# Attention and token router in one kernel: seven output row buffers, a router with all its input tiles in memory, the first expert's split on other engines

## The chip, the cores and the metric

The kernel runs on one core of one Trainium2 chip. The metric is device time in microseconds (us) of one execution; lower is better. The kernel before took 998.89 us (median of 3 runs, 995.35 to 1001.09).

## The reference

```python
# 1 attention: batch 4, 8 heads, 576 positions, head size 64, stride 32
scores = q @ k.T / 8
#   heads 0-3 see the last 32 positions; heads 4-7 see earlier positions with the same pos % 32
attn = softmax(masked scores) @ v            # -> x (2304 tokens, 512)
# 2 mixture of experts: 8 experts, 512 -> 1024 -> 512, one expert per token
logits = x @ w_gate;  e_idx = argmax(logits)
gate_w = softmax(logits)[e_idx];  eom = sigmoid(x @ w_output_gate)
out[mask] = gate_w * eom[:, e] * (relu(x[mask] @ w1[e]) @ w2[e])
# 3 RMS norm and gated MLP, 512 -> 1536 -> 512
xn = x / rms * rms_g
y = (silu(xn @ w_gate) * (xn @ w_val)) @ w_out
```

All of it is float32. The kernel multiplies in fp32r and splits each operand into a high part (rounded to fp32r) and a low part (the rest), so that three products stand for one.

## The kernel before

The code gives every engine (PE, DVE, ACT, POOL, and SP for transfers) its own stream in a fixed order; the streams meet only at semaphores. Five stages follow each other.

**Attention.** 4 batches of 14 units (6 of 96 local query rows, 8 of 72 strided ones), 56 in all. For a unit PE transposes q and k (L1240), makes scores (L1254, L1264), transposes the probabilities (L1274) and multiplies by v (L1286). DVE takes the row maximum (L897), copies the transposed probabilities (L905) and normalises (L914, L917, L922) into a row buffer `x_out`; POOL stores that buffer to DRAM as `x_rows` (L532). There are two such buffers, so `normalise` waits for the store of two units earlier (`x_stored`). PE's product of the next unit waits for `normalise` (`attn_copied`). In the last batch DVE also splits two 128x2048 chunks of expert 0's `w1` in four halves (`early_split`, L947 and L949), after units 47 to 50.

**Router.** The 18 token tiles (128x512) are read back by SP into six buffers `x_g`, transposed by PE (L1331) into three PSUM banks, copied by ACT as the high part (L707), subtracted by DVE as the low part (L958). Three tiles are a group; its logits are 8 matmuls (L1343), copied by ACT (L714). PE transposes one tile ahead of the logits: after the logits of a group only one tile of the next group has been transposed. After all 6 groups PE turns the logits back in 18 small transposes (L1374).

**Routing.** DVE alone finds the expert of each token and its place (L1027 to L1082, in a chain), with three small stretches of PE work; `slot_tok` (L1082) lists the tokens of the 25 slots of 128 tokens. DVE then makes the tables of the slots and the token scales (L1084 to L1104) and splits the chunks 2 and 3 of expert 0 and the four chunks of expert 1 (L988, L991).

**Experts.** For each slot POOL gathers rows (L568), PE transposes them (L1397), ACT copies them twice (L742 high part, L743 raw), POOL subtracts (L575), PE multiplies `up` (L1418) and `down` (L1434), POOL makes the low part of h (L584), and DVE splits the next expert's weights (L988, L991).

**Gated MLP.** 6 passes over 384 tokens (L1511, L1529).

## Time and profile before

| | |
|---|---|
| median of 3 runs | 998.89 us (995.35 to 1001.09) |
| the profiled execution's own time, its span | 997.99 us, 996.4 us |
| PE busy, weight loads | 935.6 us (94%), 819.0 us (82%) |
| DVE, ACT, POOL busy | 453.2, 326.2, 234.5 us |
| attention, to the last product with v | 0 to 146.8 us |
| router, to the last small transpose | 146.8 to 172.9 us |
| routing, to `slot_tok` | 172.9 to 186.2 us |
| first `up` matmul, second slot's `up` | 195.8 us, 207.4 us |
| experts and gated MLP | to 996.4 us |

The profile names a group of instructions by its line, engine and tiles. The granted clock of PE stands as a share of full speed: 1.00 is 2.4 GHz, 0.50 is 1.2 GHz. A bracket at a row's end tells how long the engine stood idle before it and what ended that.

### The profile page before, as it was taken

How to read it: one execution, taken by the hardware profiler on the slowest of the kernel's cores; microseconds unless marked ns; L12 is line 12 of the kernel's file. 1: busy time of each engine (PE TensorE's matmuls, PEld its weight loads, DVE VectorE, ACT ScalarE, POOL GpSimd, SP SyncE). 2: the span in 40 equal slices, each digit the busy share in tenths (PEclk: the TensorE clock that was granted, in tenths of full speed). 3: DMA queues.
4: the chain of work that ended last, by engine and by line, in shares of the span. 5: the costliest groups of instructions: out<-in, count | busy, mean ns of one | idle time of the engine just before them, and what ended most of it. 6: DMA issues, size and time to landing. Idle time of an engine off the chain costs nothing.

```text
span 996.4 us, 17076 instructions
## 1 busy us (share of the span) xinstructions
PE 935.6 (94%) x5584; PEld 819.0 (82%) x5585; DVE 453.2 (45%) x758; ACT 326.2 (33%) x767; POOL 234.5 (24%) x294
## 2 busy tenths in 40 slices
PE   9999986289999999999958999999999999999998
PEld 6788764178888888888847999999999999999997
DVE  5588764962462466627015533333333333332322
ACT  5466534044444444444422222121211211221111
POOL 2233320254654655546321000000000000000000
PEclk9699959599999999999987999999999999999999
DMA  7576763281542545517113001001001000000000
GB/s 170 126 178 167 208 201 116 66 325 47 207 156 102 206 158 206 184 46 233 47 40 130 1 22 43 1 22 43 0 21 42 0 21 19 23 0 0 33 1 33
DMA packets 94404, 90.72 MB, mean 91 GB/s; under 512 B 65088, under 2 KB 65536, under 8 KB 94368
## 3 DMA queue, kind: packets, MB, share of 16 engines
q1 hardware_dynamic: 84640, 67.68, 22.2%
q0 software_dynamic: 6128, 16.01, 5.1%
q10 hardware_dynamic: 3600, 6.57, 1.7%
q8 instruction: 21, 0.34, 0.1%
q14 instruction: 15, 0.12, 0.0%
HBM read 74.23 MB, written 16.00 MB: 91 GB/s over the span
## 4 chain that ended last, share of the span: by engine, by line
PE 89%; DVE 5%; DMA 3%; issue 1%; ACT 1%; POOL 0%; ACTq 0%; DVEq 0%; POOLq 0%
PE ps L1511 30%; PE ps L1529 15%; PE ps L1434 14%; PE ps L1418 13%; PE ps L1286 3%; PE ps L1264 3%; PE ps L1446 2%; PE ps L1274 2%; PE ps L1240 2%; DMA x_rows<-x_out 2%; PE ps L1397 1%; PE ps L1254 1%; PE ps L1343 1%; PE ps L1488 1%; DVE arena L991 1%
## 5 line engine op out<-in xcount | busy, mean ns | idle before, releaser
L1511 PE MATMUL ps<-n_t,arena 128*128 (+1 forms) x1728 | 314.7, 337 | 1.4 <-DVE n_t L1159 1.4
L1511 PEld LDWEIGHTS ps<-n_t,arena 128*128 128x128 f32 x1728 | 304.9, 189 | 8.2 <-DVE n_t L1159 1.8
L1529 PE MATMUL ps<-arena,u_split 128*128 128x512 f32 x648 | 164.0, 397 | 0.9 <-DVE u_split L1172 0.9
L1418 PE MATMUL ps<-arena,x_t 128*128 x600 | 144.4, 397 | 6.2 <-POOL x_t L575 3.4
L1434 PE MATMUL ps<-arena,h_t 128*128 x600 | 145.3, 396 | 3.5 <-POOL h_t L584 3.5
L988 DVE CAST arena<-stage 128x2048 fp32r<-128x2048 f32 x39 | 65.9, 1691 | 171.8 <-PE ps L1434 168.6
L1529 PEld LDWEIGHTS ps<-arena,u_split 128*128 128x128 f32 x648 | 119.7, 188 | 24.2 <-ACT u_split L839 1.3
L1418 PEld LDWEIGHTS ps<-arena,x_t 128*128 128x128 f32 x600 | 112.1, 190 | 29.0 <-issue 6.8
L1434 PEld LDWEIGHTS ps<-arena,h_t 128*128 128x128 f32 x600 | 110.6, 188 | 28.8 <-issue 6.5
L1165 DVE TENSOR_TENSOR act_u<-act_u,ps 128x384 f32<-128x384 f32 x72 | 39.8, 553 | 184.5 <-ACT act_u L828 184.5
L584 POOL TENSOR_TENSOR h_t<-h_raw_t,h_t 128x512 fp32r<-128x512 f32 x50 | 87.3, 1748 | 128.3 <-ACT h_raw_t L764 127.9
L991 DVE TENSOR_TENSOR arena<-stage,arena 128x2048 fp32r<-128x2048 f32 x39 | 101.4, 2599 | 1.3
L828 ACT ACTIVATE act_u<-ps 128x384 f32<-128x384 f32 x72 | 35.3, 491 | 194.7 <-PE ps L1511 194.7
L621 POOL COPY y_ids<-dest 128x1 uint32 (+1 forms) x19 | 3.4, 182 | 283.5 <-PE ps L1488 281.4
L839 ACT ACTIVATE u_split<-act_u 128x384 fp32r<-128x384 f32 x72 | 37.8, 525 | 98.2 <-DVE act_u L1167 98.2
L1172 DVE TENSOR_TENSOR u_split<-act_u,u_split 128x384 fp32r<-128x384 f32 x72 | 40.2, 558 | 46.4 <-ACT u_split L839 46.4
L676 ACT ACTIVATE probs<-ps,neg_max 72x72 f32<-72x72 f32 (+1 forms) x224 | 56.6, 334 | 3.7 <-POOL neg_max L541 3.7
L772 ACT ACTIVATE ps<-ps 128x512 f32<-128x512 f32 x25 | 14.6, 582 | 113.5 <-PE ps L1434 113.5
L751 ACT ACTIVATE h_raw<-ps 128x512 f32<-128x512 f32 x50 | 30.7, 613 | 58.8 <-PE ps L1418 58.8
L532 POOL DMA_DIRECT2D x_rows<-x_out x56 | 29.5, 527 | 82.6 <-DVE x_out L922 76.3
L1159 DVE TENSOR_TENSOR n_t<-ps,n_t 128x512 fp32r<-128x512 f32 x18 | 12.4, 691 | 63.3 <-ACT n_t L819 63.3
L1167 DVE TENSOR_TENSOR act_u<-act_u,ps 128x384 f32<-128x384 f32 x72 | 39.9, 553 | 2.5
(164 smaller groups left out, 896.3 us busy)
## 6 DMA issues: line engine op xcount, KB each, us to landing
stage<-in_moe_w_dram SPq DMA_DIRECT2D x30, 1024.0 KB, 5.2
y_slots<-y_out ACTq DMA_DIRECT2D x25, 256.5 KB, 2.7
x_g<-x_rows SPq DMA_DIRECT2D x18, 256.0 KB, 3.2
out_dram<-o_buf SPq DMA_DIRECT2D x18, 256.0 KB, 2.0
v_local<-in_v_dram SPq DMA_DIRECT2D x24, 128.0 KB, 2.7
stage<-in_moe_w_gate_dram SPq DMA_DIRECT2D x3, 1024.0 KB
stage<-in_moe_w_val_dram SPq DMA_DIRECT2D x3, 1024.0 KB, 5.0
stage<-in_moe_w_out_dram SPq DMA_DIRECT2D x3, 1024.0 KB, 5.0
```

The source lines that it names most:

```text
L584: pool.tensor_tensor(h_t[:, 1, rows, :], h_raw_t[:, rows, :], h_t[:, 0, rows, :].bitcast(FP32), ALU.subtract).then_inc(h_low, 1)
L676: last = act.activation(probs[0:nq, j % 2, ch, 0:nk], ps[0:nq, 2 + 2 * (j % 2) + ch // 2, at:at + nk], ACT.Exp, bias=neg_max[0:nq, j % 2, ...
L839: act.activation(u_split[:, j % 2, 0, :], act_u[:, j % 2, :], ACT.Copy).then_inc(u_high, 1)
L988: dve.tensor_copy(high, stage[:, place, :]).then_inc(high_ready, 1)
L991: dve.tensor_tensor(low, stage[:, place, :], high.bitcast(FP32), ALU.subtract)\
L1165: dve.tensor_tensor(act_u[:, r, :], act_u[:, r, :], ps[:, r, 0:MT], ALU.mult).then_inc(gated, 1)
L1167: dve.tensor_tensor(act_u[:, r, :], act_u[:, r, :], ps[:, 2 + r, 0:MT], ALU.mult).then_inc(u_ready, 1)
L1172: dve.tensor_tensor(u_split[:, r, 1, :], act_u[:, r, :], u_split[:, r, 0, :].bitcast(FP32), ALU.subtract).then_inc(u_low, 1)
L1418: last = mm_(ps[:, f, :], x_t[:, pa, cc, :], arena[:, bass.ds(off + col, 512)], start=cc == 0 and n == 0, stop=cc == KD - 1 and n == 2)
L1434: last = mm_(ps[:, 6, :], h_t[:, pa, cc, :], arena[:, bass.ds(off + col, 512)], start=cc == 0 and n == 0, stop=cc == KF - 1 and n == 2)
L1511: last = mm_(ps[:, 2 * n + j % 2, 0:MT], arena[:, col:col + P], rows, start=cc == 0 and i == 0, stop=cc == KD - 1 and i == 2)
L1529: last = mm_(ps[:, 4 + t, :], u_split[:, j % 2, pa, t * P:(t + 1) * P], arena[:, at + pb * CH:at + pb * CH + 512], start=j == 0 and i == 0 ...
```

## The change

1. `x_out` has 7 buffers (`XO`) with a semaphore each; `normalise` waits for the store of seven units earlier, and not at all in the first units.
2. `early_split` is gone from DVE. ACT makes the four high parts (`early_high_part`, 128x1024 each) inside the router, one before each of the first four `copy_logits`; POOL makes the four low parts (`early_low_part`) after its last store.
3. The 18 tiles of x each have a place of their own; SP loads 9 of them as soon as the first two batches are stored, 4 more after the third and 5 after the last, all ahead of the chunks 2 and 3 of expert 0.
4. The router is written out without loops. Its transposes use four PSUM banks and run three tiles ahead; the small transposes of a group's logits follow one group later.
5. The first half of the routing (up to `r_g`) is done in two halves of 9 tiles, each after its own `logits_ready`.
6. POOL makes the first part of `id_parts`, ACT the second; PE's matmuls with them wait per three tiles.
7. Slot 0: ACT copies only the high part, DVE subtracts straight from PSUM (`x0_low`). DVE splits chunk 2 ahead of that and chunk 3 behind the token scales.

```diff
+XO = 7
-        x_out = w("x_out", [P, 2, HL * DH])
+        x_out = w("x_out", [P, XO, HL * DH])
-        XG_BANK = [0, 1, 4]
+        XG_BANK = [0, 1, 4, 5]
...
@@ SP
-            rows_stored(2)
-            for t in range(2 * MTT):
-                load_x(t)
+            for batches, tiles in ((2, range(0, 2 * S // P)), (3, range(2 * S // P, 3 * S // P)),
+                                   (B, range(3 * S // P, NT))):
+                rows_stored(batches)
+                for t in tiles:
+                    load_x(t)
             for ch in range(2, EC):
                 expert_chunk(ONE(0), ch, ch, before=ch - 1)
-            for t in range(2 * MTT, NT):
-                if t == 2 * MTT:
-                    rows_stored(3)
-                if t == 3 * S // P:
-                    rows_stored(B)
-                load_x(t)
...
@@ POOL, after the last store
+            def early_low_part(half):
+                ch, first = divmod(half, 2)
+                n = CH // 2
+                at = ch * CH + first * n
+                pool.wait_ge(early_high, half + 1)
+                low = pool.tensor_tensor(arena[:, at + PART:at + PART + n], stage[:, 2 + ch, first * n:(first + 1) * n],
+                                         arena[:, at:at + n].bitcast(FP32), ALU.subtract)
+                if first:
+                    low.then_inc(chunks_ready, 1)
+
+            for half in range(4):
+                early_low_part(half)
...
+            pool.wait_ge(in_slot_ready, 1)
+            pool.tensor_tensor(id_parts[:, :, 0, :], in_slot[:, :, :],
+                               t_edge[:, :].unsqueeze(2).to_broadcast([P, NT, SLOTS]), ALU.mult).then_inc(parts_ready, 1)
             pool.wait_ge(slots_known, 1)
...
-            x_low_part(0)
@@ ACT
+            for k in range(MTT):
+                copy_high_x(k)
+            for g in range(NM):
+                for k in range((g + 1) * MTT, min((g + 2) * MTT, NT)):
+                    copy_high_x(k)
+                if g < 4:
+                    early_high_part(g)
+                copy_logits(g)
...
+            def copy_first_xT():
+
+                act.wait_ge(x_tr_ready, 1)
+                src = ps[:, 2, :].rearrange("p (c t) -> p c t", c=KD)
+                act.activation(x_t[:, 0, :, :], src, ACT.Copy).then_inc(x_copied, 1)
...
@@ DVE
-                if not (isinstance(n, int) and n < 2):
-
-                    dve.wait_ge(x_stored[r], stores_before(j, n))
-                dve.tensor_tensor(x_out[0:nq, r, :].rearrange("p (h d) -> p h d", h=HL), heads[:, :, 0:DH],
+                if b_off is not None:
+
+                    dve.wait_ge(x_stored[j % XO], b_off * (16 * UNITS // XO) + j // XO * 16)
+                dve.tensor_tensor(x_out[0:nq, j % XO, :].rearrange("p (h d) -> p h d", h=HL), heads[:, :, 0:DH],
...
-                if n in EARLY_SPLITS:
-                    early_split(EARLY_SPLITS.index(n))
...
-            dve.wait_ge(logits_ready, 1)
...
+            for half in range(2):
+                at, n = half * (NT // 2), NT // 2
+                now = slice(at, at + n)
+                wide = lambda ap: ap.unsqueeze(2).to_broadcast([P, n, E])
+                dve.wait_ge(logits_ready, half + 1)
...
-            dve.tensor_tensor(id_parts[:, :, 0, :], in_slot[:, :, :], in_slots(t_edge[:, :]), ALU.mult)
-            dve.tensor_scalar(id_parts[:, :, 1, :], in_slot[:, :, :], own_no[:, 0:1], None, ALU.mult)
...
@@ PE
+            for g in range(NM):
+                for k in range((g + 1) * MTT, min((g + 2) * MTT, NT)):
+                    transpose_x(k)
+                logits(g)
+                if g == 1:
+
+                    pe.wait_ge(attn_copied, NU)
+                if g:
+                    transpose_logits(g - 1)
+            transpose_logits(NM - 1)
```

PE's stream where attention ends and the router begins, before (L1286 is the product with v, L1331 the transposes of x, L1343 the logits; four transposes are one tile):

```order
L1286 MATMUL ps<-v_class,probs_t 72x65 x4
L1331 MATMUL ps<-ident,x_g 128x128 x4
L1286 MATMUL ps<-v_class,probs_t 72x65 x4
L1331 MATMUL ps<-ident,x_g 128x128 x12
L1343 MATMUL ps<-xg_t,gates_split 32x384 x8
L1331 MATMUL ps<-ident,x_g 128x128 x12
L1343 MATMUL ps<-xg_t,gates_split 32x384 x8
```

The same place with the change (L1295 is the product with v, L1339 the transposes of x, L1351 the logits, L1360 their small transposes):

```order
L1295 MATMUL ps<-v_class,probs_t 72x65 x4
L1339 MATMUL ps<-ident,x_g_93 128x128 x4
L1339 MATMUL ps<-ident,x_g_94 128x128 x4
L1339 MATMUL ps<-ident,x_g_95 128x128 x4
L1295 MATMUL ps<-v_class,probs_t 72x65 x4
L1339 MATMUL ps<-ident,x_g_96 128x128 x4
L1339 MATMUL ps<-ident,x_g_97 128x128 x4
L1339 MATMUL ps<-ident,x_g_98 128x128 x4
L1351 MATMUL ps<-xg_t,gates_split 32x384 x8
L1339 MATMUL ps<-ident,x_g_100 128x128 x4
L1339 MATMUL ps<-ident,x_g_101 128x128 x4
L1339 MATMUL ps<-ident,x_g_102 128x128 x4
```

Three tiles now stand ahead of the last product with v, and six ahead of the first logits, where it was one and four.

DVE's stream behind the slot tables, before (L1093 is the last table, L1096 to L1104 the token scales, L988 and L991 a chunk's split):

```order
L1093 TENSOR_SCALAR tab_off<-r_odd 1x25
L1096 TENSOR_REDUCE r_sum<-r_exp 128x18
...
L1104 TENSOR_TENSOR scale_sq<-scale_sq,tok_scale 128x18
L988 CAST arena<-stage 128x2048
L991 TENSOR_TENSOR arena<-stage,arena 128x2048
L988 CAST arena<-stage 128x2048
L991 TENSOR_TENSOR arena<-stage,arena 128x2048
```

And with the change (L1096 is the last table, L998 and L1001 a chunk's split, L1105 slot 0's low part):

```order
L1096 TENSOR_SCALAR tab_off<-r_odd 1x25
L998 CAST arena<-stage 128x2048
L1001 TENSOR_TENSOR arena<-stage,arena 128x2048
L1105 TENSOR_TENSOR x_t<-ps,x_t 128x512
L1109 TENSOR_REDUCE r_sum<-r_exp 128x18
...
L1117 TENSOR_TENSOR scale_sq<-scale_sq,tok_scale 128x18
L998 CAST arena<-stage 128x2048
L1001 TENSOR_TENSOR arena<-stage,arena 128x2048
```

Chunk 2's split and slot 0's low part have moved in front of the token scales, and chunk 3's split stays behind them.

POOL's stream behind the stores of attention, before (L532 a store, L568 a gather of rows, L575 the low part of x):

```order
L532 DMA x_rows<-x_out 72x256 x4
L568 DMA x_in<-x_rows,slot_tok 128x512 x2
L564 COPY ids_now<-slot_tok 128x1 x2
L575 TENSOR_TENSOR x_t<-x_raw_t,x_t 128x512
L568 DMA x_in<-x_rows,ids_now 128x512
```

And with the change (L533 a store, L606 the early low parts, L616 the part of `id_parts`, L569 a gather):

```order
L533 DMA x_rows<-x_out 72x256 x4
L606 TENSOR_TENSOR arena<-stage,arena 128x1024 x4
L616 TENSOR_TENSOR id_parts<-in_slot,t_edge 128x18x25
L569 DMA x_in<-x_rows,slot_tok 128x512 x2
L565 COPY ids_now<-slot_tok 128x1 x2
```

Four low parts and `id_parts` now stand in POOL's queue ahead of the gather that starts the experts.

## Rows read from the trace of the kernel before

**Rows 1.** Busy time and granted clock by stretch; the columns stand in the first row.

```profile
core 0: us, PE busy (x) PEld busy (x) DVE busy (x) ACT busy (x) POOL busy (x), PEclk, DMA share, GB/s
32.00:36.00 4.00, 4.00 (x36) 3.49 (x36) 2.29 (x8) 1.55 (x7) 0.75 (x2) 0.50 0.46 114
128.00:134.00 6.00, 5.88 (x49) 4.72 (x49) 5.83 (x14) 2.68 (x10) 0.99 (x4) 0.50 0.96 334
208.00:996.00 788.00, 766.78 (x3907) 681.38 (x3905) 306.03 (x364) 229.79 (x448) 179.79 (x153) 0.99 0.21 72
```

**Rows 2.** Timeline, PE: products with v of units 5, 19, 31, 38, 45, 54, 55.

```profile
25.06 0.86 PE L1286 MATMUL ps<-v_local,probs_t 128*96 128x65 f32 x8
...
62.09 0.86 PE L1286 MATMUL ps<-v_local,probs_t 128*96 128x65 f32 x8
...
86.85 0.86 PE L1286 MATMUL ps<-v_local,probs_t 128*96 128x65 f32 x8
...
99.82 0.68 PE L1286 MATMUL ps<-v_class,probs_t 128*72 128x65 f32 x8
...
115.53 0.82 PE L1286 MATMUL ps<-v_local,probs_t 128*96 128x65 f32 x8
...
143.38 1.20 PE L1286 MATMUL ps<-v_class,probs_t 128*72 128x65 f32 x8 [0.53 <-DVE x_out L922]
...
145.58 1.20 PE L1286 MATMUL ps<-v_class,probs_t 128*72 128x65 f32 x8 [0.15 <-DVE x_out L922]
```

**Rows 3.** Timeline, DVE: normalising waits for a store.

```profile
27.85 0.42 DVE L922 TENSOR_TENSOR x_out<-ps,rinv 96x256 f32<-96x256 f32 x1 [1.53 <-DMA x_rows<-x_out]
...
140.61 0.42 DVE L922 TENSOR_TENSOR x_out<-ps,rinv 72x256 f32<-72x256 f32 x1 [2.36 <-DMA x_rows<-x_out]
```

**Rows 4.** Timeline of the router and the first routing steps.

```profile
149.89 1.58 PE L1343 MATMUL ps<-xg_t,gates_split 128*32 128x384 f32 x8 [0.88 <-DVE xg_t L958]
151.32 1.47 PE L1331 MATMUL ps<-ident,x_g 128*128 128x128 f32 x12
151.51 0.48 ACT L714 ACTIVATE lg_t<-ps 32x384 f32<-32x384 f32 x1 [1.87 <-PE ps L1343]
152.58 1.89 DVE L958 TENSOR_TENSOR xg_t<-ps,xg_t 128x512 fp32r<-128x512 f32 x3 [2.15 <-ACT xg_t L707]
...
170.07 1.59 PE L1343 MATMUL ps<-xg_t,gates_split 128*32 128x384 f32 x8 [1.57 <-DVE xg_t L958]
171.59 1.30 PE L1374 MATMUL ps<-ident,lg_t 32*128 32x32 f32 x18
...
175.34 0.31 DVE L1039 TENSOR_TENSOR r_hot<-r_cand,r_best 128x144 bf16<-128x144 f32 x1
```

**Rows 5.** Timeline from the slot numbers to the last slot table.

```profile
181.21 0.63 DVE L1074 TENSOR_TENSOR id_parts<-in_slot,t_edge 128x450 bf16<-128x450 f32 x1
...
182.12 3.01 DVE L1077 TENSOR_SCALAR in_row<-row_no,r_lo 128x128 bf16<-128x128 bf16 x18
...
185.19 0.56 PE L1386 MATMUL ps<-id_parts,in_row 128*128 128x50 bf16 x9 [0.91 <-DVE in_row L1077]
...
186.00 0.18 DVE L1082 TENSOR_TENSOR slot_tok<-id_high,ps 128x25 uint32<-128x25 f32 x1
...
187.73 0.41 DVE L1093 TENSOR_SCALAR tab_off<-r_odd 1x25 int32<-1x25 f32 x1
```

**Rows 6.** Timeline of the first slot's start, and a later low part.

```profile
192.50 0.60 ACT L742 ACTIVATE x_t<-ps 128x512 fp32r<-128x512 f32 x1 [15.93 <-PE ps L1397]
...
193.67 1.87 POOL L575 TENSOR_TENSOR x_t<-x_raw_t,x_t 128x512 fp32r<-128x512 f32 x1 [3.89 <-ACT x_raw_t L743]
194.46 3.23 DVE L991 TENSOR_TENSOR arena<-stage,arena 128x2048 fp32r<-128x2048 f32 x1
...
195.78 7.49 PE L1418 MATMUL ps<-arena,x_t 128*128 x24 [3.40 <-POOL x_t L575]
...
212.84 1.29 POOL L584 TENSOR_TENSOR h_t<-h_raw_t,h_t 128x512 fp32r<-128x512 f32 x1
```

More of the change, by code:

```diff
@@ L256, in build @@
         attn_copied = sem("attn_copied")
-        x_stored = [sem(f"x_stored{i}") for i in range(2)]
-        x_loaded = [sem(f"x_loaded{i}") for i in range(2 * MTT)]
+        x_stored = [sem(f"x_stored{i}") for i in range(XO)]
+        x_loaded = [sem(f"x_loaded{i}") for i in range(NT)]
         gates_ready = sem("gates_ready")
@@ L709, in copy_high_x, with copy_logits @@
                                ACT.Copy).then_inc(xg_high_copied, 1)
[L711 removed]
+            def copy_logits(g):
                 act.wait_ge(lg_t_ready, g + 1)
[L713 to L721 removed]
@@ L723, in _, with early_high_part @@
-            copy_high_x(0, 0)
-            router_step(0)
-            with act.Fori(1, NM // 2 - 1) as i:
-                router_step(i * 2)
-            router_step(NM - 2, last=True)
-            act.wait_ge(rel_ready, 1)
+                act.activation(lg_t[:, g * MT:(g + 1) * MT], ps[0:4 * E, 2 + g % 2, 0:MT], ACT.Copy)\
+                   .then_inc(lg_t_copied, 1)
+            def early_high_part(half):
+                ch, first = divmod(half, 2)
+                n = CH // 2
+                at = ch * CH + first * n
+                if first:
+                    act.wait_ge(stage_loaded[2 + ch], 16)
+                else:
+                    act.wait_ge(early_loaded[ch], 16)
+                act.activation(arena[:, at:at + n], stage[:, 2 + ch, first * n:(first + 1) * n], ACT.Copy)\
+                   .then_inc(early_high, 1)
@@ L731, in _ @@
             act.activation(r_gexp[:, :], r_gsel[:, :], ACT.Exp, scale=-1.0).then_inc(gexp_ready, 1)
+            act.wait_ge(in_slot_ready, 1)
+            act.activation(id_parts[:, :, 1, :], in_slot[:, :, :], ACT.Copy, scale=own_no[:, 0:1])\
+               .then_inc(parts_ready, 1)
             def copy_xT(s, ring):
@@ L999, in split_expert @@
                           arena[:, at:at + CH], arena[:, at + PART:at + PART + CH])
-            def router_step(g0, last=False):
-                for tt in range(2 * MTT):
-                    if tt + 1 < 2 * MTT or not last:
-                        copy_low_x(g0, tt + 1)
-            copy_low_x(0, 0)
-            router_step(0)
-            with dve.Fori(1, NM // 2 - 1) as i:
-                router_step(i * 2)
-            router_step(NM - 2, last=True)
+            for k in range(NT):
+                copy_low_x(k)
             steps = [0]
@@ L1093, in _, with split_chunk @@
             dve.tensor_scalar(tab_off[0:1, :], r_odd[0:1, :], float(EXPERT), None, ALU.mult).then_inc(routed, 2)
+            def split_chunk(ch):
+                at = ch * CH
+                split(ch, ch, 2, arena[:, at:at + CH], arena[:, at + PART:at + PART + CH])
+            dve.wait_ge(chunks_ready, 2)
+            split_chunk(2)
+            dve.wait_ge(x_copied, 1)
+            dve.tensor_tensor(x_t[:, 1, :, :], ps[:, 2, :].rearrange("p (c t) -> p c t", c=KD),
+                              x_t[:, 0, :, :].bitcast(FP32), ALU.subtract).then_inc(x0_low, 1)
             dve.wait_ge(exp_ready, 1)
@@ L1104, in _ @@
             dve.tensor_tensor(scale_sq[:, :], scale_sq[:, :], tok_scale[:, :], ALU.mult).then_inc(routed, 1)
-            for ch in range(2, EC):
-                at = ch * CH
-                split(ch, ch, 2, arena[:, at:at + CH], arena[:, at + PART:at + PART + CH])
+            split_chunk(3)
             split_expert(1, 1)
@@ L1342, in logits, with transpose_logits @@
                     for part in range(2):
-                        last = mm_(ps[0:4 * E, 2 + gr, 0:MT], gates_split[:, cc, :, :].rearrange("p a e -> p (a e)"),
-                                   xg_t[:, gr, part, cc, :], start=cc == 0 and part == 0,
+                        last = mm_(ps[0:4 * E, 2 + g % 2, 0:MT], gates_split[:, cc, :, :].rearrange("p a e -> p (a e)"),
+                                   xg_t[:, g % 2, part, cc, :], start=cc == 0 and part == 0,
                                    stop=cc == KD - 1 and part == 1)
                 last.then_inc(lg_t_ready, 1)
-            def router_step(g0, last=False):
-                for tt in range(2 * MTT):
-                    if tt + 1 < 2 * MTT:
-                        transpose_x(g0, tt + 1)
-                    elif not last:
-                        transpose_x(g0 + 2, 0)
-                    if tt % MTT == MTT - 1:
-                        logits(g0 + tt // MTT, tt // MTT)
+            def transpose_logits(g):
+                pe.wait_ge(lg_t_copied, g + 1)
+                for t in range(g * MTT, (g + 1) * MTT):
+                    bank, at = divmod(t, NT // 2)
+                    last = nc.tensor.transpose(ps[:, 6 + bank, at * 4 * E:(at + 1) * 4 * E],
+                                               lg_t[:, t * P:(t + 1) * P], ident[0:4 * E, 0:4 * E])
+                if (g + 1) % (NM // 2) == 0:
+                    last.then_inc(logits_ready, 1)
             pe.wait_ge(cst_act, 1)
@@ L1409, in up @@
                 pe.wait_ge(chunks_ready, e * EC + EC // 2)
[L1410 removed]
+                if isinstance(s, int) and s == 0:
+                    pe.wait_ge(x0_low, 1)
+                else:
+                    pe.wait_ge(x_low, s)
                 if not (isinstance(s, int) and s == 0):
```

176 lines of the change are left out of this document (73 added, 103 removed).

## The prediction

> **What bounds the kernel now.** I read the busy time by stretch first. From 208 us to the end PE is busy 766.78 of 788.00 us at clock 0.99 [rows 1]; the change adds and removes nothing on PE there, so those 788 us stay, and whatever is won must be won before the second slot. Then I read the timeline of PE and DVE up to there. Attention at its good pace is bound by PE: a period of 14 units, from unit 31 to unit 45, takes 28.68 us (115.53 - 86.85). From unit 5 to unit 19 the same 14 units take 37.03 us (62.09 - 25.06), and the last ten, 45 to 55, take 30.05 [rows 2]. In both bad places DVE's normalising sits idle for the store of two units earlier, 1.53 us at 27.85 and 2.36 us at 140.61 [rows 3], PE waits behind it, and afterwards the granted clock reads 0.50, half of 2.4 GHz: at 32 to 36 us, and at 128 to 134 us [rows 1]. So the price of a stall is mostly the slow clock that follows: a product with v takes 1.20 us there against 0.68 us for the same shape [rows 2]. Between 120 and 132 us DVE also carries the four early splits, and at 128 to 134 us it is busy 5.83 of 6.00 us [rows 1]. In the router PE waits for DVE's low parts ahead of each logits (0.88 and 1.57 us [rows 4]); in the routing everything waits for DVE's chain.
>
> **Part 1, first batch.** With seven buffers the wait of 1.53 us has to outlast seven units, about 13 us, so it is gone, and with it the idle time that I take to have pulled the clock down. Then units 5 to 19 run at the steady period: 37.03 - 28.68 = 8.3 us gained. Bounds: 1.5 us if the clock falls all the same, 8.3 otherwise. I take 8.3, since in the steady batches no other wait slows PE.
>
> **Part 2, last batch.** Units 45 to 52 then take what 31 to 38 took, 99.82 - 86.85 = 12.97 us. For 53 to 55 there is no next batch to feed. Their step was 145.58 - 143.38 = 2.20 us with a product of 1.20 us [rows 2], hence 1.00 us of DVE and handing over; at full clock it is 0.68 + 1.00 = 1.68, and I take 1.8 for the rest of PE's work: 5.4 us. Three tiles are now transposed ahead of the last product: 1.47 us [rows 4] beside DVE's 1.00, 0.5 us late. Sum 18.9 against 30.05: 11.1 us gained. This holds if both the store waits and the splits go; stores at a time when SP loads 13 tiles (3.4 MB) may take longer, but seven buffers give about 12 us, while DVE's wait in this batch added only 2.36 us to the two units that two buffers cover. Low end: if the clock is down again, a unit takes the 2.20 us above plus some 0.3 for q's and k's transposes and the scores, 2.5 by my estimate; ten of them 25, a gain of 5 us.
>
> **Part 3, router to the hot mask.** Before: from the last product at 145.58 to the mask's end at 175.34 + 0.31 is 30.07 us [rows 2, 4]. Now: last normalise ends 0.68 + 1.00 = 1.7 us after the product starts; DVE's three low parts 1.89 us; first logits at 3.6. A group costs PE 1.47 (transposes) + 1.59 (logits) + 3/18 of 1.30 = 0.22 (small transposes), 3.28 us instead of 4.04 (five periods, 149.89 to 170.07). ACT has per group three copies (three times 0.60 at most, [rows 6]), 0.48 and a high part of 128x1024; the latter I bound by 0.60 us below and 1.2 us above (twice 512 columns), and take 1.1: 3.4 us at most, level with PE, so it may cost 0.1 per group and no more while copies overlap. DVE has 1.89. The last gap holds no transposes of x: 1.81 us. So the last logits start at 3.6 + 4 x 3.28 + 1.81 = 18.5; then 1.59, the copy 0.48, the small transposes 0.22 and three hand-overs of 0.04: 20.9. The first half of the routing lies in DVE's wait for these. The second half: seven steps took 175.65 - 172.89 = 2.76 us at full width [rows 4]; half as much data leaves them between 1.4 and 2.8; I take 2.0. End 22.9 (30.07 before): 7.1 gained, rounded to 7.0. Of the tiles, 13 are asked for from unit 49 on, some 11 us before the first is needed; the last five can be read only after the last store, and are needed from about 12 us after the last product.
>
> **Part 4, list of tokens.** DVE loses the two operations between 181.21 and 182.12, 0.91 us; PE's remaining matmuls behind the last mask go from nine, 0.56 us, to three, 0.2 [rows 5]: at most 1.27 us. POOL's part of 450 columns lies beside the 18 masks (3.01 us): 450/512 of a clean 1.29 us [rows 6] is 1.1 us by my estimate. But POOL and DVE get in each other's way: chunk 3's low part on DVE took 3.23 us, started at 194.46 while POOL's L575 was running until 193.67 + 1.87 = 195.54 [rows 6]. If the masks lose the whole 1.1 us, 0.1 us is left; I take 0.7. The Trainium skill ("SBUF — State Buffer", Who interferes with whom) says that DVE and GpSimd share a port pair, taken for a whole instruction by a DVE operation in a two-port mode or with two inputs in SBUF, the other waiting. That speaks against this part: by that rule the gain here is 0.1 us, by the rows without it 1.2.
>
> **Part 5, slot 0.** The path was: high copy ends 193.10, raw copy until 193.67, POOL 1.87 us [rows 6]. Now DVE's subtract of one tile, 1.89 / 3 = 0.63 us [rows 4], follows the high copy: 0.57 + 1.87 - 0.63 = 1.8 us gained. What must be done ahead of it on DVE: the tables, 188.14 - 186.18 = 1.96 us [rows 5], and chunk 2's split: L991's 3.23 us [rows 6], less if POOL leaves it alone (0.63 us per 512 columns [rows 4] gives 2.5 for 2048), and a cast of the same columns that I put at half of it. That is 5.7 to 6.8 us from `slot_tok`, while the copy ends 193.10 - 186.18 = 6.9 us after it: covered, with 0.1 to 1.2 us to spare. Chunk 2's load waits for POOL's second low part, over 15 us earlier. Should the split come out longer, each us of it costs one; the low end is 0. Chunk 3 and expert 1 are split later than before but `down` of slot 0 comes some 17 us after the first `up`; that is covered.
>
> **Sum.** 8.3 + 11.1 + 7.0 + 0.7 + 1.8 = 28.9 us. The profiled execution took 997.99 us, 0.9 below the median of the runs shown, so I forecast 969.0 us.
>
> **The rivals.**
> - *The clock falls again* in one of the two batches, because another wait (a late load with SP's early halves and 13 tiles in the queues, or DVE) makes PE idle. For it speaks that the DMA engines are 0.96 busy at 128 to 134 us [rows 1]; against it, that the steady batches never dip. It costs 8.3 - 1.5 = 6.8 us in the first or 11.1 - 5 = 6.1 in the last: 975.5.
> - *POOL's low parts hold DVE up in the router.* Each is 1024 columns, twice 1.29 us, 2.6. The rows show two-input operations stretched; the router's subtract has one input in PSUM, for which no row here shows it. If each blocks DVE fully: 4 x (2.6 - (3.28 - 1.89)) = 4.8 us, and 0.6 of part 4: 974.5.
> - *Nothing of the clock comes back* (it fell for another reason than the store waits): part 1 gives 1.5, part 2 some 5: 969.0 + 6.8 + 6.1 = 982.
> - *Slower:* POOL's queue. `id_parts` and the first gather stand behind four low parts. These begin about 5 us after the last product (logits at 3.6 follow ACT's sixth copy), and `in_slot` is ready at about 22.9 + (181.21 - 175.65) = 28.5. So a low part may take (28.5 - 5) / 4 = 5.9 us before it costs anything, then 4 us for each further us. To eat the 28.9 us it must take 13.1 us, five times the 2.6 above. Beyond 14.4 the kernel is slower by over 0.5%: 1003.
>
> **How the numbers follow.** Forecast 0.62, own range 963 to 973; clock once 0.16; POOL against DVE 0.12; no clock back 0.06; slower 0.02; a mixed case within 0.5% 0.02. For eight in ten the range takes the likeliest and the two rivals beside it: 962 to 979. Half a per cent, 5 us, is about what a measurement of this kernel can tell from no change; all cases but the last two are faster by more: faster 0.96, same 0.02, slower 0.02.
>
> **What the profile after would show.** Unit 5 to unit 19 in 28.7 us, and clock 1.00 from 10 us to the end of the router; no `normalise` that waits for a store; the last product with v at about 126 us; logits 3.3 us apart; hot mask 23 us after the last product; list of tokens about 10 us later; first `up` near 167 us. The prediction is wrong if the clock reads 0.50 in attention, if logits stay 4 us apart, if `id_parts` ends behind the masks, or if PE gets new waits after the second slot's `up`.

## The result, and the profile after

The changed kernel takes 969.58 us (median of 4 runs, 968.71 to 970.38), the kernel before 999.26 (995.35 to 1001.09): 29.7 us between the medians; ratio 0.9708, 95% interval 0.9678 to 0.9738, so 2.9% faster. The forecast was 969.0. The profiled execution took 970.38 us.

From its page; the line PEclk gives the granted clock in 40 slices of 24.2 us:

```profile
PEclk9999995999999999999969999999999999999999
```

Attention and the router don't dip any more. The seventh slice, from 145 to 170 us, holds the rest of the routing; the other one below full, the 21st, from 484 to 509 us, holds the end of the last `down`, PE's waits behind it and the start of the MLP. The span went from 996.4 to 968.7, by 27.7 us. This ledger says where. Each place is one instruction of the timeline, and the last column is the difference of the two times, so it accumulates. Of the 21.2 us in its first row, 8.7 come from units 5 to 19 (28.34 us from product to product, 37.03 before) and 12.2 from units 45 to 55 (17.81, 30.05 before).

| place | before, us | after, us | gained so far |
|---|---|---|---|
| last product with v starts | 145.58 | 124.37 | 21.2 |
| hot mask ends | 175.65 | 146.39 | 29.3 |
| list of tokens (`slot_tok`) ends | 186.18 | 156.35 | 29.8 |
| first `up` starts | 195.78 | 163.86 | 31.9 |
| second `up` starts | 207.39 | 175.37 | 32.0 |
| third `up` starts | 219.66 | 189.25 | 30.4 |
| last `down` starts | 508.55 | 478.61 | 29.9 |
| first 48 matmuls of the gate start | 531.02 | 502.63 | 28.4 |
| end of the span | 996.4 | 968.7 | 27.7 |

PE's products with v of units 5, 19, 45 and 55 after; those before are in [rows 2] (columns: start, length, engine, line, operation, out<-in, shape, count, and in brackets the idle time ahead and its releaser):

```profile
25.21 0.85 PE L1295 MATMUL ps<-v_local,probs_t 128*96 128x65 f32 x8
...
53.55 0.86 PE L1295 MATMUL ps<-v_local,probs_t 128*96 128x65 f32 x8
...
106.56 0.82 PE L1295 MATMUL ps<-v_local,probs_t 128*96 128x65 f32 x8
...
124.37 0.67 PE L1295 MATMUL ps<-v_class,probs_t 128*72 128x65 f32 x8
```

The last took 0.67 us where it took 1.20. Busy time and clock by stretch, as in [rows 1]: attention at 1.00 throughout, the second half of the routing at 0.50, and then two places that had been at full clock before, behind the first `up` and at the last `down`:

```profile
20.00:120.00 100.00, 98.19 (x1303) 85.49 (x1303) 84.42 (x252) 67.00 (x249) 37.18 (x102) 1.00 0.77 195
120.00:144.00 24.00, 21.36 (x168) 16.04 (x166) 16.95 (x42) 16.73 (x32) 11.66 (x8) 1.00 0.67 237
146.00:163.00 17.00, 3.61 (x24) 1.89 (x24) 14.30 (x50) 1.49 (x3) 5.75 (x6) 0.50 0.14 35
175.00:179.00 4.00, 3.63 (x11) 2.86 (x12) 3.96 (x2) 0.80 (x2) 3.85 (x3) 0.67 1.05 413
479.00:486.00 7.00, 6.95 (x24) 5.25 (x22) 0.01 (x1) 0.01 (x1) 0.81 (x4) 0.76 0.01 2
```

Router and routing, to be held against [rows 4]: the first and the last of the six logits on PE, an early high part on ACT and its low part on POOL, three low parts of x on DVE, the last small transposes, and the end of the hot mask:

```profile
127.75 1.57 PE L1351 MATMUL ps<-xg_t,gates_split 128*32 128x384 f32 x8
...
131.25 1.07 ACT L738 ACTIVATE arena<-stage 128x1024 fp32r<-128x1024 f32 x1
...
132.40 2.39 POOL L606 TENSOR_TENSOR arena<-stage,arena 128x1024 fp32r<-128x1024 f32 x1 [0.47 <-ACT arena L738]
...
133.57 1.89 DVE L971 TENSOR_TENSOR xg_t<-ps,xg_t 128x512 fp32r<-128x512 f32 x3 [1.26 <-ACT xg_t L721]
...
141.80 1.57 PE L1351 MATMUL ps<-xg_t,gates_split 128*32 128x384 f32 x8
...
143.94 0.37 PE L1360 MATMUL ps<-ident,lg_t 32*128 32x32 f32 x3 [0.27 <-ACT lg_t L727]
...
146.16 0.23 DVE L1043 TENSOR_TENSOR r_hot<-r_cand,r_best 128x72 bf16<-128x72 f32 x1
```

The six logits start at 127.75, 130.39, 133.53, 136.67, 139.82 and 141.80. The list of tokens and the start of slot 0, for [rows 5] and [rows 6]:

```profile
151.84 3.71 DVE L1080 TENSOR_SCALAR in_row<-row_no,r_lo 128x128 bf16<-128x128 bf16 x18
151.96 0.68 ACT L756 ACTIVATE id_parts<-in_slot,own_no 128x450 bf16<-128x450 f32 x1 [4.71 <-DVE in_slot L1077]
152.10 0.97 POOL L616 TENSOR_TENSOR id_parts<-in_slot,t_edge 128x450 bf16<-128x450 f32 x1 [11.03 <-DVE in_slot L1077]
...
156.17 0.18 DVE L1085 TENSOR_TENSOR slot_tok<-id_high,ps 128x25 uint32<-128x25 f32 x1
...
162.92 0.69 DVE L1105 TENSOR_TENSOR x_t<-ps,x_t 128x512 fp32r<-128x512 f32 x1 [1.41 <-ACT x_t L777]
163.86 8.36 PE L1431 MATMUL ps<-arena,x_t 128*128 x24 [1.68 <-DVE x_t L1105]
...
175.37 7.32 PE L1431 MATMUL ps<-arena,x_t 128*128 x24 [1.81 <-issue]
...
478.61 7.34 PE L1447 MATMUL ps<-arena,h_t 128*128 x24 [3.67 <-POOL h_t L585]
```

The first `up` took 8.36 us (7.49 before), the second 7.32 (5.71), the last `down` 7.34. The kernel before had waited nearly as long ahead of that last `down`, and ran it at full clock, as it did its second `up`. Both in its timeline:

```profile
207.39 5.71 PE L1418 MATMUL ps<-arena,x_t 128*128 x24 [2.77 <-issue]
...
508.55 5.76 PE L1434 MATMUL ps<-arena,h_t 128*128 x24 [3.51 <-POOL h_t L584]
```

Its busy time over the last `down`, with the clock as the third number from the end:

```profile
508.00:514.00 6.00, 5.45 (x24) 4.45 (x24) 0.00 (x0) 0.00 (x0) 1.91 (x5) 1.00 0.00 0
```

### The profile page after: what moved, and what is told of

It reads as the page before. It is cut to its first block, busy times and chain, and to the rows that moved or that the text cites. A ratio compares the mean times of both kernels' runs of the same rounds, so it can differ in the third digit from the quotient of the medians.

```text
span 968.7 us, 17081 instructions
## 1 busy us (share of the span) xinstructions
PE 923.4 (95%) x5584; PEld 808.3 (83%) x5585; DVE 448.2 (46%) x757; ACT 329.8 (34%) x771; POOL 244.3 (25%) x298
## 4 chain that ended last, share of the span: by engine, by line
PE 94%; DVE 2%; ACT 1%; DMA 1%; issue 1%; POOL 0%; ACTq 0%; DVEq 0%; POOLq 0%
PE ps L1524 31%; PE ps L1542 15%; PE ps L1447 15%; PE ps L1431 15%; PE ps L1295 3%; PE ps L1273 3%; PE ps L1283 2%; PE ps L1459 2%; PE ps L1249 2%; PE ps L1407 1%; PE ps L1263 1%; PE ps L1501 1%; PE ps L1339 1%; PE ps L1351 1%; PE ps L1237 1%
## 5 line engine op out<-in xcount | busy, mean ns | idle before, releaser
L1431 PE MATMUL ps<-arena,x_t 128*128 x600 | 146.9, 402 | 3.5 <-issue 1.8
L998 DVE CAST arena<-stage 128x2048 fp32r<-128x2048 f32 x39 | 66.5, 1705 | 171.9 <-PE ps L1447 167.7
L1542 PEld LDWEIGHTS ps<-arena,u_split 128*128 128x128 f32 x648 | 119.7, 188 | 24.2 <-ACT u_split L873 1.3
L585 POOL TENSOR_TENSOR h_t<-h_raw_t,h_t 128x512 fp32r<-128x512 f32 x50 | 89.3, 1788 | 129.0 <-ACT h_raw_t L798 128.6
L1001 DVE TENSOR_TENSOR arena<-stage,arena 128x2048 fp32r<-128x2048 f32 x39 | 100.4, 2575 | 1.3
L533 POOL DMA_DIRECT2D x_rows<-x_out x56 | 29.6, 529 | 67.1 <-DVE x_out L956 66.1
```

What stands on the lines that cost most here:

```text
L585: pool.tensor_tensor(h_t[:, 1, rows, :], h_raw_t[:, rows, :], h_t[:, 0, rows, :].bitcast(FP32), ALU.subtract).then_inc(h_low, 1)
L998: dve.tensor_copy(high, stage[:, place, :]).then_inc(high_ready, 1)
L1001: dve.tensor_tensor(low, stage[:, place, :], high.bitcast(FP32), ALU.subtract)\
L1431: last = mm_(ps[:, f, :], x_t[:, pa, cc, :], arena[:, bass.ds(off + col, 512)], start=cc == 0 and n == 0, stop=cc == KD - 1 and n == 2)
L1542: last = mm_(ps[:, 4 + t, :], u_split[:, j % 2, pa, t * P:(t + 1) * P], arena[:, at + pb * CH:at + pb * CH + 512], start=j == 0 and i == 0 ...
```

## The experiments

The ratios are to the kernel before, run beside each kernel on the same chip (995.4 to 1001.1 us). "Hot mask" below is its end counted from the start of the last product with v.

**1. The seven buffers alone.** The kernel before with nothing but part 1 of the change; DVE's last two batches are written out, since the split's places need it.

```diff
+XO = 7
...
-        x_out = w("x_out", [P, 2, HL * DH])
+        x_out = w("x_out", [P, XO, HL * DH])
...
-        x_stored = [sem(f"x_stored{i}") for i in range(2)]
+        x_stored = [sem(f"x_stored{i}") for i in range(XO)]
...
```

> The kernel before with seven row buffers and nothing else of the change (DVE's last two batches are written out without a loop, so that the early splits keep their units). Theory (a store wait costs mostly the slow clock that follows it): the first batch gains the whole 8.3 us, unit 5 to unit 19 in 28.7 us at clock 1.00; in the last batch the four store waits go, 4.4 us, while the four split units stay at about 3.3 us each since DVE is full. Together about 12 us, 986 to 988 us. Rival (a wait costs only itself, the clock falls for another reason): 1.5 + 4.4 us, 993 us, and clock 0.50 is still read in the first batch.

Measured: 986.63 us, ratio 0.9896 (0.9868 to 0.9925). Units 5 to 19 take 28.35 us, which is the whole gain of the first batch. Units 45 to 55 take 26.14, 3.9 less than before and 8.3 more than after. No `normalise` waits for a store any more, yet the clock is down over the early splits. Unit 45 and 55 in PE's timeline, and the stretch between in busy time and clock:

```profile
106.72 0.82 PE L1282 MATMUL ps<-v_local,probs_t 128*96 128x65 f32 x8
...
132.86 1.20 PE L1282 MATMUL ps<-v_class,probs_t 128*72 128x65 f32 x8 [0.15 <-DVE x_out L923]
```

```profile
116.00:134.00 18.00, 16.22 (x123) 13.71 (x124) 13.03 (x38) 6.11 (x23) 4.67 (x12) 0.50 0.70 245
```

So in the last batch the store waits were not the cause by themselves.

**2. The change with two buffers.**

```diff
-XO = 7
+XO = 2
```

> The changed kernel with two row buffers again, all else kept. Theory: the first batch loses its 8.3 us again; the last batch stalls on stores behind SP's loads, and the clock falls there too, another 5 to 8 us: 983 to 987 us. Rival (waits cost only themselves): at most 6 us lost, 975 us or less.

Measured: 986.09 us, 0.9887 (0.9854 to 0.992). Units 5 to 19 take 33.02 us, units 45 to 55 29.00. DVE waits 7.2 us for stores, at 11 places, and the clock falls in the first batch (between 38 and 42 us) and in the last. The first batch loses 4.7 us and not the 8.3 expected. The wait ahead of the last batch's fall, in DVE's timeline:

```profile
114.22 0.42 DVE L956 TENSOR_TENSOR x_out<-ps,rinv 96x256 f32<-96x256 f32 x1 [1.58 <-DMA x_rows<-x_out]
```

The stretch behind it, in busy time and clock:

```profile
117.00:139.00 22.00, 19.96 (x164) 17.88 (x164) 11.96 (x40) 7.08 (x30) 5.38 (x14) 0.50 0.76 234
```

Without any split on DVE, the clock is down for 22 us behind a wait of 1.58, in which PE itself stood idle for 1.27 us. The rest of the change is intact here: hot mask 22.19 us after the last product.

**3. The early split back on DVE.** The change with the four splits again in DVE's last units, and none on ACT and POOL.

```diff
-            for half in range(4):
-                early_low_part(half)
...
-                if g < 4:
-                    early_high_part(g)
...
+                if n in EARLY_SPLITS:
+                    early_split(EARLY_SPLITS.index(n))
```

> The changed kernel with the early split of expert 0's first two chunks back on DVE, after units 47 to 50, and gone from ACT and POOL. Theory (DVE is the bound in those units): four units take 3.3 instead of 1.8 us, 6 us lost; if PE's idle share also pulls the clock down, 3 us more; the router wins 0.3 us back from ACT: 975 to 979 us. Rival (seven buffers alone would have done, DVE's splits are absorbed): 970 to 971 us.

Measured: 980.56 us, 0.9836 (0.9778 to 0.9894), above the 975 to 979 expected. Units 5 to 19 take 28.35 us; units 45 to 55 take 27.50, 9.7 more than in the change; nothing waits for a store. The clock is 1.00 from 20 us up to the splits. Busy time and clock over them:

```profile
115.00:135.00 20.00, 17.67 (x137) 15.40 (x138) 14.10 (x40) 7.49 (x26) 4.71 (x12) 0.51 0.63 218
```

The three runs with the two kernels make a square for the last ten units:

| units 45 to 55, us | early splits on DVE | none on DVE |
|---|---|---|
| two buffers | 30.05 (before) | 29.00 (experiment 2) |
| seven buffers | 26.14 and 27.50 (experiments 1 and 3) | 17.81 (after) |

Either cause alone costs 8.3 to 11.2 us, both together 12.2. They don't add up: the traces show one and the same effect in all of them, the half clock, and that can be had only once. Either half of the edit by itself buys 1.1 to 3.9 us in this batch; the second half buys the rest.

**4. One tile ahead in the router.** The transposes of x run one tile ahead, in three PSUM banks as before; resident tiles, early splits on ACT and POOL, and the halves stay.

```diff
-        XG_BANK = [0, 1, 4, 5]
+        XG_BANK = [0, 1, 4]
...
-            for k in range(MTT):
-                transpose_x(k)
+            transpose_x(0)
...
-                for k in range((g + 1) * MTT, min((g + 2) * MTT, NT)):
+                for k in range(g * MTT + 1, min((g + 1) * MTT + 1, NT)):
```

> The changed kernel with the router's transposes one tile ahead and in three banks as before, with the tiles resident, the small transposes in the groups and the halves kept. Theory (what the router won is the order on PE): logits 4.0 us apart again, the last gap 4.0 instead of 2.0 us, hot mask 28 us after the last product with v instead of 22.0, about 6 us lost, 975 us. Rival (the gain is from the small transposes and the halves): at most 2 us lost, 971 us.

Measured: 975.22 us, 0.9802 (0.9766 to 0.9837). The hot mask ends 29.94 us after the last product, against 22.02 with the change and 30.07 before. PE waits for DVE ahead of each logits; the first and the last two of the six:

```profile
126.78 1.58 PE L1350 MATMUL ps<-xg_t,gates_split 128*32 128x384 f32 x8 [0.48 <-DVE xg_t L970]
...
144.25 1.57 PE L1350 MATMUL ps<-xg_t,gates_split 128*32 128x384 f32 x8 [1.14 <-DVE xg_t L970]
...
148.71 1.58 PE L1350 MATMUL ps<-xg_t,gates_split 128*32 128x384 f32 x8 [1.57 <-DVE xg_t L970]
```

The logits are 4.03 and then 4.46 to 4.49 us apart, and 3.14 in the change. The 0.4 us above the 4.04 of before come with the small transposes (0.37 us), which stand here in PE's queue ahead of the transposes of x and so on the path. They don't come from ACT's early high part: ACT makes none between the last two logits, and these are 4.46 us apart as well; and experiment 3, whose ACT makes none at all, has its logits 3.14 to 3.15 us apart as the change has. From the last logits to the mask's end it takes 4.60 us here and 4.59 in the change, 5.58 before. Of that 1.0 us, 0.7 come from the halves (from the end of the last small transposes to the mask's end it takes 2.08 us, 2.76 before) and 0.3 from the small transposes, of which 3 instead of 18 are left behind the last logits. All the rest of this stage, 7.9 us between this kernel and the change, comes from the order on PE. The whole run loses only 5.6 of them, and 1.6 of the difference are the second `up`, which took 5.71 us here and 7.32 in the change.

**5. Both parts of `id_parts` on DVE.**

```diff
-            pool.tensor_tensor(id_parts[:, :, 0, :], in_slot[:, :, :],
-                               t_edge[:, :].unsqueeze(2).to_broadcast([P, NT, SLOTS]), ALU.mult).then_inc(parts_ready, 1)
...
-            act.activation(id_parts[:, :, 1, :], in_slot[:, :, :], ACT.Copy, scale=own_no[:, 0:1])\
-               .then_inc(parts_ready, 1)
...
+            dve.tensor_tensor(id_parts[:, :, 0, :], in_slot[:, :, :], in_slots(t_edge[:, :]), ALU.mult).then_inc(parts_ready, 1)
+            dve.tensor_scalar(id_parts[:, :, 1, :], in_slot[:, :, :], own_no[:, 0:1], None, ALU.mult).then_inc(parts_ready, 1)
```

> The changed kernel with both parts of id_parts on DVE again. Read from the end of the hot mask to the list of tokens, now 9.96 us. Theory (the 18 masks took 3.71 instead of 3.01 us because POOL's part ran beside them): the masks take 3.0 us again, DVE's own two parts 0.9 us, so 10.2 us. Rival (the masks are slower for another reason, such as their increments every three tiles): 3.7 us for the masks, 10.9 us in all.

One run: 969.58 us. From the mask's end to `slot_tok` it takes 10.30 us, 9.96 in the change. The 18 masks in DVE's timeline, and the shortest, median and longest of them in ns:

```profile
152.10 3.01 DVE L1077 TENSOR_SCALAR in_row<-row_no,r_lo 128x128 bf16<-128x128 bf16 x18
...
L1077 DVE TENSOR_SCALAR in_row<-row_no,r_lo x18: 247/248/250, 152.1 to 154.9; 128x128 bf16<-128x128 bf16 x18
```

In the change one mask alone, the third, fills DVE from 152.3 to 152.9 us:

```profile
152.17 0.94 DVE L1080 TENSOR_SCALAR in_row<-row_no,r_lo 128x128 bf16<-128x128 bf16 x1
```

The masks take 3.01 us with nothing on POOL or ACT beside them and 3.71 with POOL's 0.97 us, and the whole loss of 0.70 lies in the third mask: it took 0.95 us where all others took 0.24 to 0.25, and it ended at 153.11, right behind the end of POOL's instruction (153.06) and 0.47 us behind that of ACT's (152.64). So it is POOL that it waited for, and not ACT or the steps of three tiles, which this run has too. Moving the parts lets the masks start 1.03 us sooner after `in_slot` starts (0.54 us against 1.57) and costs them 0.70. What the step gains in all, 0.34 us, is too little for the time of a run to show; the durations of the masks carry the finding.

**6. Slot 0's low part on POOL, through a raw copy,** as in the kernel before.

```diff
-                act.activation(x_t[:, 0, :, :], src, ACT.Copy).then_inc(x_copied, 1)
+                act.activation(x_t[:, 0, :, :], src, ACT.Copy)
+                act.activation(x_raw_t[:, :, :], src, ACT.Copy).then_inc(x_copied, 1)
...
+            pool.tensor_tensor(x_t[:, 1, :, :], x_raw_t[:, :, :], x_t[:, 0, :, :].bitcast(FP32),
+                               ALU.subtract).then_inc(x0_low, 1)
...
-            dve.wait_ge(x_copied, 1)
-            dve.tensor_tensor(x_t[:, 1, :, :], ps[:, 2, :].rearrange("p (c t) -> p c t", c=KD),
-                              x_t[:, 0, :, :].bitcast(FP32), ALU.subtract).then_inc(x0_low, 1)
```

> The changed kernel with slot 0's low part from a raw copy on POOL again, DVE's splits where the change put them. Read from the list of tokens to the first up, now 7.51 us. Theory (the path is copy, low part, up): a second copy (0.5 us) and POOL's 1.3 to 1.9 us instead of DVE's 0.7: 8.6 to 9.2 us. Rival (the first up waits for something else, such as the gather or the weights): 7.5 us still.

One run: 975.38 us. From `slot_tok` to the first `up` it takes 9.53 us, 7.51 in the change:

```profile
165.83 2.05 POOL L624 TENSOR_TENSOR x_t<-x_raw_t,x_t 128x512 fp32r<-128x512 f32 x1 [1.91 <-ACT x_raw_t L781]
...
168.12 8.64 PE L1432 MATMUL ps<-arena,x_t 128*128 x24 [3.58 <-POOL x_t L624]
```

That is 2.0 us for this edit, more than the 1.1 to 1.7 expected, as POOL's subtract took 2.05 us. The run is longer than the change by more, and part of that lies where both programs do the same: its units 45 to 55 took 19.36 us, since here the clock fell in the last units of attention, behind two waits of PE for DVE of 0.56 and 0.57 us. Busy time and clock there (0.93):

```profile
118.00:124.00 6.00, 4.82 (x57) 3.98 (x55) 4.70 (x17) 2.40 (x11) 2.52 (x6) 0.93 1.03 363
```

The change's tail has the same waits and kept its clock, in its two traces and in those of experiments 5, 7 and 8; it seems to stand near an edge there.

**7. Keeping PE busy in the routing.** Three theories were left for the 4.2 us given back behind the first `up`: the clock, loads, or waits on other engines. This kernel adds 52 matmuls of ones with ones whose result nobody reads, in PE's waits between the router and the second `up`.

```diff
+            spin(6, 4)
             pe.wait_ge(hot_ready, 2)
...
+            spin(20, 4)
             for t in range(NT):
...
+            spin(16, 6)
             pe.wait_ge(routed, 2)
...
+            spin(5, 6)
             up(0, e0, off0)
             transpose_slot(1, 1)
             transpose_h(0)
+            spin(5, 6)
             up(1, e1, off1)
```

> The changed kernel with 52 dummy matmuls (128x512, bf16, into banks that nobody reads) on PE in the waits of the routing and before the first two slots' up: 6 before the ranks, 20 before the token list, 16 before slot 0's transposes, 5 and 5 before the two ups. Theory (PE idle is what pulls the clock down, and what the routing costs beyond its own time is the half clock after it: 8.36 and 7.32 us for the first two ups against 5.46): clock stays at 1.00, both ups take 5.5 us, 4 to 5 us gained, 965 us. Rival (the clock falls here for another reason, or the slow ups wait for weights): no gain, 969 to 972 us with up to 3 us of dummy work on the path.

Measured: 966.29 us, 0.9699 (0.964 to 0.9757); span 965.5. The first two `up` in PE's timeline:

```profile
163.29 5.74 PE L1433 MATMUL ps<-arena,x_t 128*128 x24 [0.60 <-DVE x_t L1105]
...
173.16 5.74 PE L1433 MATMUL ps<-arena,x_t 128*128 x24 [1.70 <-issue]
```

Busy time and clock over both, here and then in the change:

```profile
164.00:185.00 21.00, 19.30 (x96) 15.42 (x95) 19.03 (x14) 6.45 (x13) 11.72 (x6) 1.00 0.87 329
...
164.00:185.00 21.00, 19.19 (x73) 15.42 (x74) 19.10 (x16) 6.32 (x12) 10.85 (x6) 0.79 0.81 310
```

With no fewer loads under way (the DMA engines 0.87 busy, 0.81 in the change) both `up` take 5.74 us. The third starts at 185.45 instead of 189.25. It was the clock and not the loads. But further on it falls as before: 0.75 from 460 to 500 us.

**8. The same at the last `down`.** Experiment 7 and `spin` ahead of the last `down`, behind it, and between the first transposes of the MLP.

```diff
+            spin(13, 2)
             down(SLOTS - 1, e, off)
+            spin(34, 2)
...
                 transpose_n(0, t)
+                if t:
+                    spin(4, 2)
```

> The kernel of the run with dummy matmuls in the routing, and further dummy matmuls between experts and gated MLP: 13 before the last down, 34 behind it, 4 behind the second and third transposes of the first tokens. Theory (idle PE pulls the clock down): the last down takes 5.5 instead of 7.3 us and the first 48 gate and value matmuls about 8.4 instead of 10.8 us, 4 us better than with dummies in the routing alone, some 962 us. Rival: the dummies only put work into the path, or the clock falls all the same: 966 us or more.

Measured: 962.65 us, 0.9672 (0.9646 to 0.9697); span 962.6. The last `down`, and the first 48 matmuls of the MLP:

```profile
473.55 5.71 PE L1449 MATMUL ps<-arena,h_t 128*128 x24 [0.71 <-POOL h_t L585]
...
496.24 8.62 PE L1531 MATMUL ps<-n_t,arena 128*128 128x384 f32 x48
```

The first of these takes 5.71 us instead of 7.34, and the MLP begins 6.4 us earlier than in the change. Its first 48 matmuls are 2.2 us shorter, but that isn't in this execution's end: from their start to the end of the span it is 466.4 us here and 466.1 in the change. It is not PE that loses it. The last matmul ends at 956.95, 2.2 us earlier after their start than in the change, but the span ends 5.68 us behind it, 3.24 in the change: of the last three transfers of the output, two took 4.5 us to land and not 2.0. The shortest, median and longest time of these three from issue to landing, in this trace and then in that of experiment 9, which begins its 48 matmuls as this one does (8.60 us) and takes 463.9 us to the end:

```profile
DMA to landing us min/median/max: 2.0/4.5/4.5
...
DMA to landing us min/median/max: 2.0/2.0/2.0
```

So the 2.2 us can be had, and are had in the trace of experiment 9. Why two of the transfers were slow here isn't shown.

**9 and 10. The tail of attention too, beside the change itself.** Experiment 8 with two such matmuls in each of the last three units and 42 behind the last `down`; beside it, on the same chip and in the same rounds, the change once more.

```diff
                 transpose_probs(j, n)
+                if isinstance(n, int) and n >= NU - 3:
+                    spin(2, 0)
...
-            spin(34, 2)
+            spin(42, 2)
```

> The run with dummy matmuls in the routing and between experts and gated MLP, with two more dummies in each of the last three units of attention, where PE waits 0.57 us per unit for DVE (in one run of otherwise equal attention the clock fell there), and 42 instead of 34 behind the last down. Theory (idle PE pulls the clock down, there too): clock 1.00 through attention and router in every run, less spread between runs, 961 to 962.5 us. Rival (the dummies delay the last products with v): 963 us or more.

> The changed kernel itself once more, beside the run above on one chip: 969.6 us as before, so that the version with dummies stands 0.8 to 0.9% below it in the same rounds. If the dummies were worth nothing the two would agree.

Measured: 961.98 us (960.54 to 962.5, 5 runs), 0.9649 (0.962 to 0.9678), against 970.46 (969.21 to 971.24, 5 runs), 0.9736 (0.9707 to 0.9766), for the change. That is 8.5 us, 0.87%, and the two sets of runs don't overlap. The runs of this kernel are spread as widely as those of the change (1.96 and 2.03 us), so the narrower spread that was expected did not come. Busy time and clock of this kernel and then of the change's second run:

```profile
144.00:180.00 36.00, 29.72 (x147) 18.08 (x148) 31.52 (x74) 7.47 (x15) 15.17 (x11) 0.95 0.51 180
...
144.00:180.00 36.00, 18.10 (x76) 13.34 (x77) 30.97 (x71) 5.95 (x12) 12.57 (x9) 0.62 0.48 172
```

From 120 to 144 us the clock is 1.00 in both, and from 180 to 500 us it is 1.00 here and 0.97 in the change. PE's 11.6 us more of busy time from 144 to 180 us is idle time filled with work that is thrown away, and the kernel is shorter for it. This is the best version of the study. Over experiment 8 it has no gain that the runs could tell (961.98 against 962.65).

## Why the prediction came out as it did

The marks that I had set came out thus: units 5 to 19 in 28.34 us (28.7 forecast), the last product with v at 124.37 (126), the hot mask 22.02 behind it (23), the list of tokens 9.96 later (10), the first `up` at 163.86 (167). The clock, which I wanted at 1.00 until the end of the router, was there. That the total fits within 0.6 us is luck, since two errors cancel: up to the first `up` 31.9 us were gained where I had summed 28.9 (31.6 in the five parts, 0.3 in the rest of attention), and 4.2 us of them went again in a stretch that I had called unchanged.

- **Part 1, first batch** (forecast 8.3): 8.7. Experiment 1 gives it by the buffers alone, with clock 1.00 from 20 us on. Experiment 2 loses only 4.7 of it with the same two buffers: its longest wait there, 1.66 us, comes ahead of 35.98 us and not of 27.85. Why the stores come at other times wasn't tried.
- **Part 2, last batch** (11.1): 12.2. The forecast said that it holds if both the store waits and the splits go, and experiments 1 to 3 show that both must. But the rival with half clock here was priced at 6.1 us, and with either cause left it was 8.3 to 11.2: both of its ends were off, 17.8 us at full clock where I had 18.9, and 26.1 to 29.0 at half clock where I had 25.
- **Part 3, router to the hot mask** (7.0): 8.05. The spacing was 3.14 us, not 3.28, and the first logits came 3.4 us after the last product, as I had it at 3.6. ACT's early high part took 1.07 us (I took 1.1) and was hidden: in experiment 3, without it, the logits are as far apart. The halves of the routing gave 0.7: its second half took 2.08 us, where I had 2.0, against 2.76 before.
- **Part 4, list of tokens** (0.7): 0.57. I had POOL's part at 1.1 us and the masks' loss at somewhere between nothing and all of it; it was 0.97 and 0.70 us (3.71 against 3.01). The value between the two came nearest, and for DVE's loss it was a guess, not a working. The mechanism was a full wait: the third mask ended only behind POOL's instruction, and 0.70 and not 0.97 us were lost, as DVE still had the first two masks to finish when POOL's began. The Trainium skill ("SBUF — State Buffer", Who interferes with whom) says that whichever of the two issues first holds the shared port pair for the whole instruction, and the other is blocked; this trace agrees, with one mask of 0.95 us ending 0.05 us behind POOL's.
- **Part 5, slot 0** (1.8): 2.09, and 2.02 by experiment 6.
- **"Those 788 us stay"** is the step that failed. I read PE's busy time from the second slot on and took it as fixed, and left out that its clock isn't. The second `up` (7.32 for 5.71 us) gave back 1.6 us, the slots up to the last `down` 0.5, the last `down` and what follows it 1.5, the MLP 0.7, by the ledger. Experiments 7 and 8 return the clock and with it the time: the third `up` 3.8 us earlier, the MLP 6.4. But what the ledger books as given back at the last `down` and in the MLP isn't shown to come from the change. Experiment 1 has there the code and the wait of the kernel before, and its last `down` took 8.48 us and its MLP 466.1 as in the change; the kernel before took 5.76 and 465.3 in the one trace that there is of it:

```profile
495.32 8.48 PE L1430 MATMUL ps<-arena,h_t 128*128 x24 [3.51 <-POOL h_t L585]
```

Of the rivals, *POOL's low parts hold DVE up in the router* is refuted: DVE's three subtracts took 1.89 us with POOL's 2.39 running beside them for 1.22 us (132.40 to 134.79 against 133.57 on), as in [rows 4] without it. The Trainium skill ("SBUF — State Buffer", Who interferes with whom) says that a DVE operation with at most one input in SBUF, outside the two-port modes, doesn't contend with GpSimd, and the trace agrees. POOL's queue had 11.03 us to spare ahead of `id_parts`, so the slower case was far off. *The clock falls again* did not happen in either batch; it happened where I had not looked, behind the first `up` and at the last `down`. Experiments 2 and 3 show how near it was: either half of the edit left out loses 11.0 or 16.5 us of the whole gain. *Nothing of the clock comes back* fell with experiment 1: the buffers alone bring the first batch to 28.35 us.

What stays open is why the clock falls at one idle time and not at the next like it. Ahead of the last `down` PE waited 3.51 us in the kernel before and had 1.00 there; it waited as long in experiments 1, 2, 4 and 5, and the `down` took 8.48, 7.37, 8.62 and 7.35 us for 5.76; with 3.67 us it took 7.34 in the one trace of the change and 8.29 in the other. So neither the change nor the length of the wait decides it alone. The second `up` took 5.71 and 5.74 us in the kernel before and in experiment 1, and 7.10 to 7.36 in the two traces of the change and in experiments 2, 3, 5 and 6; but in experiment 4, where the instructions from the last logits on are those of the change, it took 5.71. No run here separates these.

## What to carry to other kernels

A stall on TensorE's path costs what it delays and then what the half clock costs behind it, so two small stalls in one stretch may be worth little singly and much together (here 1.1 to 3.9 us singly, 12.2 together): remove them in one edit, or test them as a square of four kernels. A stretch whose work an edit doesn't touch is not thereby unchanged; read its clock as well as its busy time, and look at what the faster part ahead of it leaves idle. Where PE must wait and matmuls of substance follow, matmuls whose result nobody reads may fill the wait: 8.5 us of 970 here.

## What the runs showed of the hardware

- The clock can fall at waits much shorter than those I had in mind. In experiment 6 the clock read 0.93 at 118 to 124 us, where PE had waited only 0.56 and 0.57 us, while the change itself, with the same waits, stayed at 1.00. The Trainium skill ("TensorE: Matmul & The Clock Gate", A second HAM failure mode: psum-queue depth-cycling) tells of another kernel, in which frequent micro-idles between groups of matmuls make the clock go to and fro between its two levels; this one run agrees that short idle times can go ahead of a fall, and doesn't show more.
- A DVE instruction can wait in full for one of POOL's: one mask of 0.95 us instead of 0.25 beside POOL's 0.97 (experiment 5).
- POOL's gather took longer beside DVE's work in SBUF. The second of the first two took 2.02 us with DVE's cast of chunk 2 beside it and ended 0.84 us behind the cast's end, under the subtract:

```profile
157.98 1.21 DVE L998 CAST arena<-stage 128x2048 fp32r<-128x2048 f32 x1
158.01 2.02 POOL L569 DMA_INDIRECT x_in<-x_rows,slot_tok  x1 [0.30 <-issue]
159.22 2.29 DVE L1001 TENSOR_TENSOR arena<-stage,arena 128x2048 fp32r<-128x2048 f32 x1
...
162.96 0.97 POOL L569 DMA_INDIRECT x_in<-x_rows,ids_now  x1 [1.27 <-PE ps L1407]
```

The same gather in the kernel before, with no split on DVE beside it:

```profile
188.47 0.96 POOL L568 DMA_INDIRECT x_in<-x_rows,slot_tok  x1 [0.30 <-issue]
```

- A later gather of the changed kernel took 0.97 us, with only DVE's low part of slot 0 and two small operations beside it. The chunk's low part took 2.29 us beside that gather and POOL's two small copies, and 3.23 in [rows 6], across one of POOL's subtracts.
